# A fused recurrence and mixture-of-experts kernel: engine orders of the recurrence rebuilt, experts chosen without row norms, one turn of slot 0 moved

**Trace summary.** How to read it: one execution, slowest core, us unless ns; L and a number is a source line. 1 busy time by engine, 2 the same in 40 slices (tenths; PEclk the granted TensorE clock), 3 DMA queues, 4 the chain that set the end, 5 groups by cost and what they waited for, 6 DMA issues and landing times.

```text
span 729.1 us, 13940 instructions
## 1 busy us (share of the span) xinstructions
PE 708.9 (97%) x4863; PEld 641.3 (88%) x4863; DVE 334.1 (46%) x562; ACT 288.8 (40%) x557; POOL 190.8 (26%) x197
## 2 busy tenths in 40 slices
PE   7999999999989999999999999999999999999997
PEld 6787777889989999999999988988988989889887
DVE  6777777759745545455465541211312213112121
ACT  6677777644335434355354432212123022031130
POOL 3656666402320120200000003115033042141242
PEclk9999999999999999999999999999999999999999
DMA  7857776245463454423342440000000000010001
GB/s 211 250 171 221 230 212 202 61 130 157 129 200 107 130 162 140 129 86 104 113 130 86 129 130 1 0 12 33 0 22 22 0 33 11 0 43 0 19 25 43
DMA packets 73057, 70.79 MB, mean 97 GB/s; under 512 B 20521, under 2 KB 61481, under 8 KB 73025
## 3 DMA queue, kind: packets, MB, share of 16 engines
q1 hardware_dynamic: 69952, 60.95, 28.1%
q0 software_dynamic: 3072, 9.44, 4.1%
HBM read 60.88 MB, written 9.49 MB: 97 GB/s over the span
## 4 chain that ended last, share of the span: by engine, by line
PE 82%; issue 8%; ACT 4%; DVE 2%; POOL 2%; DMA 1%; ACTq 0%; POOLq 0%; DVEq 0%
PE b_a L760 9%; PE b_a L762 9%; PE b_a L761 9%; PE bank L762 8%; PE bank L761 8%; PE bank L760 8%; PE b_y L760 6%; PE b_y L761 5%; PE b_y L762 5%; PE bank L739 3%; PE bank L730 3%; PE b_y L719 2%; PE b_y L698 2%; ACT yT L993 1%; POOL xs L619 1%
## 5 line engine op out<-in xcount | busy, mean ns | idle before, releaser
L645 POOL TENSOR_TENSOR p_lo<-prod,p_hi 128x512 fp32r<-128x512 f32 x42 | 53.9, 1284 | 333.3 <-ACT p_hi L1143 333.3
L1140 ACT COPY a_sb<-b_a 128x512 f32<-128x512 f32 x48 | 28.2, 587 | 218.3 <-PE bank L762 218.3
L1522 DVE TENSOR_TENSOR prod<-bank,a_sb 128x512 f32<-128x512 f32 x48 | 33.2, 692 | 165.7 <-ACT a_sb L1140 165.7
L1478 DVE SCALAR_TENSOR_TENSOR h_lo<-b_a,h_hi 128x432 fp32r<-128x432 f32 x64 | 38.9, 607 | 97.2 <-ACT h_hi L1093 97.2
L1093 ACT ACTIVATE h_hi<-b_a 128x432 fp32r<-128x432 f32 x64 | 34.0, 531 | 124.3 <-PE b_a L762 124.0
L1168 DVE TENSOR_TENSOR w_lo<-w_raw,w_hi 128x768 fp32r<-128x768 f32 x72 | 67.9, 956 | 5.3 <-ACT w_hi L1059 1.2
L762 PE MATMUL b_a<-x_hi,w_lo 128*128 128x432 f32 x192 | 68.7, 358 | 0.0
L760 PE MATMUL b_a<-x_hi,w_hi 128*128 128x432 f32 x192 | 68.7, 358 | 0.0
L761 PE MATMUL b_a<-x_lo,w_hi 128*128 128x432 f32 x192 | 68.7, 358 | 0.0
L1059 ACT CAST w_hi<-w_raw 128x768 fp32r<-128x768 f32 x72 | 58.5, 833 | 0.0
L760 PE MATMUL b_a<-m_hi,w_hi 128*128 128x512 f32 x144 | 56.1, 390 | 0.6 <-DVE w_lo L1168 0.6
(11 more groups left out here) (243 smaller groups left out, 1612.8 us busy)
## 6 DMA issues: line engine op xcount, KB each, us to landing
w_raw<-sets SPq DMA_DIRECT2D x80, 192.0 KB, 3.4
w_raw<-sets SPq DMA_DIRECT2D x40, 384.0 KB, 4.1
ring_all<-qkvf SPq DMA_DIRECT2D x24, 384.0 KB, 3.5
ring_fc<-qkvf SPq DMA_DIRECT2D x24, 192.0 KB, 3.5
ring_all<-qkvf SPq DMA_DIRECT2D x24, 192.0 KB, 2.6
x_recurrence<-x_all SPq DMA_DIRECT2D x24, 192.0 KB, 3.2
w_sb<-w_t SPq DMA_DIRECT2D x8, 512.0 KB, 4.7
wo_sb<-w_out SPq DMA_DIRECT2D x8, 192.0 KB, 3.3
```

The lines of the kernel that those rows point to most:

```text
L645: pool.tensor_tensor(p_lo[:, f, :], prod[:, f % 2, :], p_hi[:, f, :].bitcast(F32), ALU.subtract).then_inc(pl_done, 1)
L1140: act.copy(a_sb[:, f % 2, :], b_a[f % 2][:]).then_inc(as_done, 1)
L1478: dve.scalar_tensor_tensor(out=h_lo[:, f % 2, 0:SW], in0=b_h[f % 2][:, 0:SW], scalar=0.0, in1=h_hi[:, f % 2, 0:SW].bitcast(F32), op0=ALU.m ...
L1522: dve.tensor_tensor(prod[:, f % 2, :], b_b[f % 2][:], a_sb[:, f % 2, :], ALU.mult).then_inc(pr_done, 1)
```

**Old kernel.**

| | us |
|---|---|
| median of 3 runs | 732.8 |
| lowest and highest run | 729.74, 733.24 |
| the profiled execution | 730.94 |
| its span | 729.1 |
| outside the span | 1.8 |
| TensorE busy | 708.9 (97%) |
| VectorE, ScalarE, GpSimd busy | 334.1, 288.8, 190.8 |

**Computes.**

```python
# 1. recurrence: B=4, H=8, S=768, D=48
for t in range(S):
    state = sigmoid(f_logit[t])[:, None] * state + outer(k[t], v[t])
    y[t] = q[t] @ state
x = y as (3072 tokens, 384)
# 2. mixture of experts: 8 experts, one per token, 384 -> 1024 -> 384
xn, en = x / (norm(x) + 1e-6), expert_emb / (norm(expert_emb) + 1e-6)
logits = xn @ en.T / tau
expert = argmax(logits);  gate = softmax(logits)[expert]
x = gate * (relu(x @ w1[expert]) @ w2[expert])
# 3. dense layers
out = ((x @ w1) * (x @ w2)) @ w3 @ w_out
```

**Change tried.** The diff has five parts.

1. VectorE's order in a step of the recurrence: `scale_k` works on tile s+1 instead of s+2 and stands behind `carry`; `copy_kT` stands ahead of `low_logs`. ScalarE's: `high_w3` stands ahead of `copy_yT`. SyncE's queue is changed to suit (`load_qk` one tile later; three of the last stores earlier).
2. The flag is found within the last steps (`find_least`, `find_flag`); its transpose goes to bank b_qT.
3. The experts are chosen from logits scaled by `scale_e` (the experts' norms and 1/tau) alone, since a row's norm does not move its own maximum. The square root of the experts' norms is taken in ScalarE's step NT - 2, that of the rows' norms after the last step; the rows' norms enter the gates only (`shift_logits`, `find_gates`), behind `low_w34(0)` and `low_w34(3)`.
4. In slot 0 the turn stands at f = 4, elsewhere at 3.
5. GpSimd's constants are written at step NT - 1, `ones` at the start.

```diff
+def turn_at(t):
+    return TURN_AT + 1 if isinstance(t, int) else TURN_AT
...
 # SyncE, stage
-            load_qk(i + 2, (u + 2) % RING)
+            load_qk(i + 1, (u + 1) % RING)
...
 # TensorE, step
             if isinstance(s, int) and s == NT:
                 w34_product(0, range(2))
+                pe.wait_ge(least_done, 1)
+                pe.transpose(b_qT[0:1, 0:P], least_e[:], ident[:]).then_inc(least_turned, 1)
...
-        w34_product(0, range(2, 4))
-        pe.wait_ge(least_done, 1)
-        pe.wait_ge(rl_done, NT)
-        pe.transpose(b_x[0:1, 0:P], least_e[:], ident[:]).then_inc(least_turned, 1)
-        w34_product(0, range(4, KF))
+        w34_product(0, range(2, KF))
...
-                if turning and f == TURN_AT:
+                if turning and f == turn_at(t):
                     turn(t + 1)
...
 # ScalarE, step
+            if part:
+                high_w3(*part)
             if (i := tile_of(s, -1)) is not None:
                 copy_yT(i)
             if (i := tile_of(s, 3, 2)) is not None:
                 logs(i, r + 3)
...
-            if part:
-                high_w3(*part)
...
+            if isinstance(s, int) and s == NT - 2:
+                act.wait_ge(rl_done, NORM_AT + 1)
+                act.activation(rt[:, 64 + NT:64 + NT + E], nsq[:, NT:NT + E], ACT.Sqrt).then_inc(norm_done, 1)
...
         act.wait_ge(flag_step, 4)
-        act.activation(rt[:, 64:64 + NT + E], nsq[:], ACT.Sqrt).then_inc(norm_done, 1)
-        act.wait_ge(shift_done, 1)
-        act.activation(Px, Lx, ACT.Exp).then_inc(prob_done, 1)
+        act.wait_ge(nsq_done, NT)
+        act.activation(rt[:, 64:64 + NT], nsq[:, 0:NT], ACT.Sqrt).then_inc(norm_done, 1)
...
+            if f1 == 1:
+                act.wait_ge(shift_done, 1)
+                act.activation(Px, Lx, ACT.Exp).then_inc(prob_done, 1)
...
 # VectorE, step
                 carry(i, r + 3)
+            if (i := tile_of(s, 1)) is not None:
+                scale_k(i, r + 1)
             if (i := tile_of(s, 0)) is not None:
                 mask(i)
             if (i := tile_of(s, 2)) is not None:
                 bound(i)
+            if isinstance(s, int) and s == NT:
+                find_flag()
             if (i := tile_of(s, -1)) is not None:
                 take_rows(i, (r + RING - 1) % RING)
-            if (i := tile_of(s, 3, 1)) is not None:
-                low_logs(i, r + 3)
...
                 copy_kT(i, r + 1)
-            if (i := tile_of(s, 2)) is not None:
-                scale_k(i, r + 2)
+            if (i := tile_of(s, 3, 1)) is not None:
+                low_logs(i, r + 3)
             if part:
                 low_wo(*part)
+            if isinstance(s, int) and s == NT - 1:
+                find_least()
+                scale_experts()
...
 # VectorE, routing
-        dve.wait_ge(norm_done, 1)
...
-        link(dve.tensor_tensor(Lx, raw_logits[:], scale_e, ALU.mult))
-        link(dve.tensor_tensor(L, Lx, by_tile(rt[:, 160:160 + NT]), ALU.mult))
+        link(dve.tensor_tensor(L, raw_logits[:], scale_e.unsqueeze(1).to_broadcast([P, NT, E]), ALU.mult))
         link(dve.tensor_reduce(rt[:, 192:192 + NT], L, AXX, ALU.max))
-        dve.tensor_tensor(Lx, L, by_tile(rt[:, 192:192 + NT]), ALU.subtract).then_inc(shift_done, 1)
...
+        def shift_logits():
+            dve.wait_ge(norm_done, 2)
+            link(dve.tensor_scalar_add(rt[:, 96:96 + NT], rt[:, 64:64 + NT], EPS_NORM))
+            link(dve.reciprocal(rt[:, 128:128 + NT], rt[:, 96:96 + NT]))
+            dve.tensor_tensor(Lx, Lx, by_tile(rt[:, 128:128 + NT]), ALU.mult).then_inc(shift_done, 1)
+
+        def find_gates():
+            dve.wait_ge(prob_done, 1)
+            link(dve.tensor_reduce(rt[:, 256:256 + NT], Px, AXX, ALU.add))
+            link(dve.tensor_scalar_add(rt[:, 288:288 + NT], rt[:, 256:256 + NT], EPS_SUM))
+            link(dve.reciprocal(gate, rt[:, 288:288 + NT]))
+
         low_w34(0)
+        shift_logits()
         low_w34(1)
...
         low_w34(3)
+        find_gates()
```

More of the change, by code:

```diff
@@ L200, in build @@
     rt = early("rt", [P, 512])
+    scale_e = early("scale_e", [P, E])[:]
     least_e = early("least_e", [P, 1])
@@ L432, in _ @@
         stage(NT // RING - 1, 0)
-        load_v(NT - 3, 1)
-        load_last(NT - 6, 2)
-        save_last(NT - 5, 3)
-        load_qk(NT - 1, 3)
-        for i in range(NT - 4, NT):
-            if i >= NT - 2:
-                load_v(i, i % RING)
+        for i in range(NT - 3, NT):
+            load_v(i, i % RING)
+            load_last(i - 3, (i - 3) % RING)
+            save_last(i - 2, (i - 2) % RING)
+            if i < NT - 1:
+                load_qk(i + 1, (i + 1) % RING)
+            store_x((i - RING) // B, i % B)
+        for i in range(NT - 2, NT):
             load_last(i - 1, (i - 1) % RING)
@@ L442, in _ @@
         load_last(NT - 1, (NT - 1) % RING)
-        for i in range(NT - 7, NT):
+        for i in range(NT - 4, NT):
             store_x(i // B, i % B)
@@ L603, in step @@
                 low_w3(*part)
-            if isinstance(s, int) and s == 2:
+            if isinstance(s, int) and s == NT - 1:
                 whole_constants()
-            if isinstance(s, int) and s == 3:
                 counted_constants()
@@ L1249, in step, with find_least, scale_experts, find_flag @@
                 copy_kT(i, r + 1)
-            if (i := tile_of(s, 2)) is not None:
-                scale_k(i, r + 2)
+            if (i := tile_of(s, 3, 1)) is not None:
+                low_logs(i, r + 3)
             if part:
                 low_wo(*part)
+            if isinstance(s, int) and s == NT - 1:
+                find_least()
+                scale_experts()
+        def find_least():
+            for r in range(RING):
+                dve.wait_ge(last_landed[r], 16 * (NT // RING))
+            dve.tensor_reduce(least_e[:], e_all[:].rearrange("p i j -> p (i j)"), AXX, ALU.min
+                              ).then_inc(least_done, 1)
+        def scale_experts():
+            dve.wait_ge(small_in, 16)
+            link(dve.reciprocal(rtau[:], tau_sb[:]))
+            dve.wait_ge(norm_done, 1)
+            link(dve.tensor_scalar_add(rt[:, 96 + NT:96 + NT + E], rt[:, 64 + NT:64 + NT + E], EPS_NORM))
+            link(dve.reciprocal(rt[:, 128 + NT:128 + NT + E], rt[:, 96 + NT:96 + NT + E]))
+            link(dve.tensor_scalar(scale_e, rt[:, 128 + NT:128 + NT + E], rtau[:, 0:1], None, ALU.mult))
+        def find_flag():
+            dve.wait_ge(least_turned, 1)
+            dve.tensor_reduce(flag_f[:, 0:1], b_qT[0:1, 0:P], AXX, ALU.min).then_inc(flag_step, 1)
+            dve.wait_ge(flag_step, 1)
+            dve.tensor_scalar(flag_f[:, 1:2], flag_f[:, 0:1], float(np.exp(-LEAST)), None, ALU.is_lt
+                              ).then_inc(flag_step, 1)
+            dve.wait_ge(flag_step, 2)
+            dve.tensor_copy(flag[:], flag_f[:, 1:2]).then_inc(flag_done, 1)
         def first_clamp(i):
@@ L1279, in _ @@
         dve.wait_ge(const_done, 1)
-        dve.wait_ge(small_in, 16)
-        dve.reciprocal(rtau[:], tau_sb[:])
-        for r in range(RING):
-            dve.wait_ge(last_landed[r], 16 * (NT // RING))
-        dve.tensor_reduce(least_e[:], e_all[:].rearrange("p i j -> p (i j)"), AXX, ALU.min).then_inc(least_done, 1)
-        dve.wait_ge(least_turned, 1)
-        dve.tensor_reduce(flag_f[:, 0:1], b_x[0:1, 0:P], AXX, ALU.min).then_inc(flag_step, 1)
-        dve.wait_ge(flag_step, 1)
-        dve.tensor_scalar(flag_f[:, 1:2], flag_f[:, 0:1], float(np.exp(-LEAST)), None, ALU.is_lt).then_inc(flag_step, 1)
-        dve.wait_ge(flag_step, 2)
-        dve.tensor_copy(flag[:], flag_f[:, 1:2]).then_inc(flag_done, 1)
         dve.wait_ge(flag_done, 1)
```

25 lines of the change are left out of this document (8 added, 17 removed).

**After the run.** The kernel now needs 1.6% less time.

| | kernel before | changed kernel |
|---|---|---|
| median | 731.84 us (729.74 to 733.24, 4 runs) | 719.78 us (719.52 to 720.14, 4 runs) |
| profiled execution | 730.94 us, span 729.1 | 719.52 us, span 717.6 |

The ratio is 0.984, with a 95% interval of 0.981 to 0.9865: the changed kernel is 1.6% faster. 722.0 us was forecast, with a range of 717.5 to 727.5.

What follows compares the result with a forecast made beforehand. TensorE was busy 97% of the span, with 20 us to find, before 230 us. Recurrence -8.1, tail and routing +0.2, slot 0 -1.8 sum to -9.7 us: 722.0, put between 721.2 and 723.1; range 717.5 to 727.5, chance 0.48.

Steps and rivals of the forecast that it cites:

- The recurrence: Tiles 1 to 19, 18 steps: s_sum and yT come sooner, steps of 5.62 us, a gain of 8.1 us.
- The bound by TensorE alone: Recurrence, rival: TensorE alone sets the step at 5.53 us, -9.8 there, 720.3 us in all; chance 0.20.
- The hold-ups by GpSimd: Recurrence: w_lo on GpSimd delays ks and the mask by about 0.85 us, so steps take 5.6 to 5.65.
- the slow end of the range, 5.8: Recurrence, rival: GpSimd's hold-ups come in every step, lg_lo included; steps of 5.8 us, 725.2 us in all; chance 0.19.
- the slow rival: Recurrence, rival: w_lo leads ks in every step, closing a one-step loop of 6.7 us; 738 us in all; chance 0.05.
- The rival in which the gain is spent: Recurrence, rival: an unseen wait keeps steps near 6.05 us; -3 in all, 729 us; chance 0.08.
- The Trainium skill: Recurrence: its SBUF rule, taken strictly, puts steps near 5.8 us; the trace was said to agree for qs, not L546.
- The start-up: Up to tile 1: no change, since it hangs on a load of the fifth tile that keeps its place.
- The tail: Last tiles: a table load and square root on ScalarE delay yT of tile 22, +0.8 us.
- The routing: Up to the rank's product: the rank comes some 3 us sooner and TensorE's wait at L831 goes, -1.5 us.
- the wait at the first turn: After the routing: ids come at +0.2 us, so TensorE, 0.7 early, stands 0.9 us for the gathers.
- The turn: Slot 0, second turn: it comes one f, 3.53 us, later, so the wait of 1.83 us goes, -1.8 us.

Runs made afterwards that it cites:

- the sixth experiment: The changed kernel with GpSimd's low part of w3 made by a one-input copy instead of a subtraction (values wrong): 717.35 us, ratio 0.9801.
- the fourth: The changed kernel with high_w3 back behind the logs on ScalarE, where the kernel before had it: 719.49 us.
- the ninth experiment: The changed kernel with the turn in slot 0 back at f = 3, as in the kernel before: 724.85 us, ratio 0.9888.
- the third experiment: The changed kernel with the load of q and k of tile 4 again issued ahead of that of f of tile 5: 721.33 us.
- the experiments 1 and 2: The kernel before with, in 1, only the recurrence's new orders: 723.82 us; in 2, only slot 0's turn at f = 4: 729.68 us.

**Why the prediction was right.**

**The recurrence** was the right mechanism with two sizes that were off and nearly made up for each other. The bound by TensorE alone is 5.43 us a step, not 5.53: the step between tiles 19 and 20, which showed no idle time, still was not the shortest, and 18 x 5.43 = 97.7. The hold-ups by GpSimd were undersized: I added 0.1 a step over that bound, and it is 0.28 (102.78 - 97.74 = 5.0 us over 18 steps). The copy in place of w_lo takes 3.7 of these 5.0 away, so w_lo is what costs. I gave the hold-up 0.85 us in every other step; five of the 18 steps take 6.0 to 6.4, that is 0.6 to 0.95 over the bound, six 0.1 to 0.4, and seven are at the bound. I had tied the slow end of the range, 5.8, to lg_lo being held up beside qs. It is held up in all steps but one (1.15 us on average between 60 and 120 us, in place of 0.55), and the mean step is 5.71, not 5.8: the condition of that rival came true and its price did not. That it goes away in the next step because w_hi is late itself was right, and is why the slow rival did not come. Mean step: 5.62 foretold, 5.71 measured, -6.5 us in place of -8.1. The rival in which the gain is spent has a slip: 18 steps of 6.05 are 108.9 us, a gain of 0.4 and not of 1.3, so it stood for 730 and not 729.

**The Trainium skill**, SBUF — State Buffer, "Who interferes with whom", says that a VectorE instruction with two SBUF inputs contends with any GpSimd instruction that reads SBUF. I had set the trace against it, as holding only for GpSimd's two-input passes. The copy of the sixth experiment decides for the page there (ks 0.93 beside it, 0.55 alone), the clamp L552 against it (ks 0.59 in the fourth). lg_lo beside qs (1.16 in place of 0.55) agrees with the page too. No run here shows what sets the clamp apart from the copy.

**The start-up** is the step that failed: I said "the start-up to tile 1 is the same". It became 2.0 us shorter. The wait of 1.48 us for qs at L730 was in the profile of before, and I took it to hang on a load that keeps its place. It does hang on it, and the load landed at different times: the clamp that waits for it starts at 17.89 in the profile of before and at 16.74 in that of the later turn alone, with the same code up to there. In the second of these TensorE waits only 0.34. In the twelve profiles with the changed order it starts at 15.88 to 16.87, and TensorE never waits; four of these twelve began as early as the two of the old order, or within 0.5 us of it. Their stretch from the first turn of qs to tile 1 is 13.64 to 13.68 throughout. The load itself is issued at 13.66 us in the profile of before and at 13.23 in the changed kernel's, and the clamp follows 4.2 and 2.7 us after. It can hardly be the load of qk of the sixth tile, which no longer stands in the queue: that one was issued at 17.68 us, 0.2 before the clamp. So 1.5 of the 2.0 us hang on when one load lands, and whether that is the changed order or chance stays open, with two profiles of the old order; as far as it is chance, it was luck for the kernel and not foreseen. The other 0.5 us is the step from tile 0 to tile 1, which has the new order too: 7.38 us before, less the 1.48, is 5.9 (and 6.24 less 0.34 is 5.9 as well in the later turn alone); 5.43 after. The exchange of load_f and load_qk has no part in it.

**The tail**: the table load delays yT of tile 22, +0.45 in place of +0.8. The root one step later takes it away, which shows that the table load was the cause.

**The routing**: -1.8 at the rank against -1.5 (13.87 us from tile 22 in the three profiles with the old routing, 12.10 to 12.13 in the eleven with the new), and the wait at the first turn 0.25 in place of 0.9. Its sum with the tail, +0.2 foretold, is -1.0 (0.45 - 1.76 + 0.29). The change of the chain itself was right: from the rank to ids 10.72 us after, 10.07 before. What was off was ids: against tile 22 they come 1.1 us sooner than before (10.07 + 13.87 less 10.72 + 12.11), where I had 0.6, since the instructions added to the chain cost 0.65 and not 0.9 to 1.0, and the rank came 0.3 sooner. What I did not price is the clock behind this wait. Of the 39 runs of the kernel before that were timed beside the experiments, 21 have a mean granted clock of 0.996 to 0.998 and a median of 732.3 us, 18 have 0.999 or 1.000 and 730.8; the 52 runs of the changed kernel and of the variants with neither this wait nor the early turn all have 0.999 or more. So the new routing most likely saves another 1.6 us in about half of the runs, which the comparison of the two profiles, both at full clock there, does not show. In the ten runs of the later turn alone the two groups do not differ so (729.6 and 729.8), so the size of it in the medians stays open.

**The turn**: -2.1 against -1.8. The working holds: the batch is 0.96 us later relative to the first turn (worked out from 23.21 us in the ninth experiment and 22.25 before), where I had 1.1. What I did not see is what it would have cost to leave the turn at f = 3: 4.5 us in the changed kernel's profile and 5 by the medians, 1 to 2 in two of six runs, though in the kernel before it cost 1.9.

**The sum** -9.7 became -11.5. Of the 1.8 between them the start-up gives 2.0, the first turn 0.6, the turn 0.3, the rank 0.3 and the tail 0.3 in the kernel's favour; the loop takes 1.6 back. The forecast of 722.0 was nearer than its parts deserve, and that is luck: the right case was chosen in the loop, but its shortfall of 1.6 and the start-up's unforeseen gain of 2.0 fell on opposite sides.

**What to carry to other kernels.**

Moving an instruction between engines or steps moves its waits too: what is queued behind the instruction that waits, on its own engine, decides the price more than the instruction's duration does (the low parts exchanged: 0.66 us of work, 7.5 us lost). A wait that two changes share is priced once alone and once in company; the turn was worth 1.9 us alone and 4.5 in the changed kernel's profile. A wait of TensorE can cost more than its length: look at the granted clock behind it, in more than one profile. Before an early difference between two profiles is put down to an edit, look whether the same instructions take the same time ahead of the edit.

**What the runs showed of the hardware.**

TensorE begins at about half speed (ten transposes take 2.33 us in place of 1.25). It is at full speed by 6.5 us in five profiles, at about 7.5 in one, and between 10 and 11.8 in eight, although the granted clock in the profile's windows reads 1.00 in the changed kernel (6.4 to 9.5 us) and in the third experiment (6.4 to 11.6 us) alike. This moves the first turn of qs by up to 2.2 us, about as much as the spread of a kernel's runs here. Four more transposes ahead of it left the runs as far apart as before.

Behind a wait of TensorE the granted clock fell in some profiles and not in others, and the length of the wait does not tell which. It fell behind 2.80 us (0.66 over 5 us, 1.8 us lost), and behind 1.42 us in the experiments 1 and 2 (0.81 and 0.62, 0.89 and 0.54 over twice 3 us, 1.6 us lost each). It did not fall behind 1.44 us at the same place in the kernel before, nor behind 1.83 us and 1.09 us at the second turn: there the windows read 1.00 and products took 0.36 us.

VectorE's instructions with two inputs in SBUF take longer beside some of GpSimd's: ks 1.35 to 1.66 us beside a subtraction and 0.93 beside a copy in place of 0.55, lg_lo 0.86 to 1.28 beside the multiplication of qs, but 0.59 for ks beside the clamp.
